# Delta-rule attention and two expert layers: keys and queries turned from the token layout, beta loaded once by rows, lengths read off the Gram's diagonal

## The diff under test

Keys and queries are no longer loaded a second time in a padded layout; TensorE turns them by 64-column matmuls from the rows by token, slot by slot. Beta is loaded once for all groups, by rows of 32 tokens in the layout of the inversion problems, from ScalarE's queue. The squared lengths are read from the diagonal of the Gram blocks, and the chain of 8 small operations on them runs on VectorE right before each inversion. Values have two buffers, and some tiles lie elsewhere. The Gram products of group g+2 are split around the read of the deltas.

```diff
-UPDATE0 = (13, 14)
-SUBTRACT1 = (17, 18)
-NORMS = (8, 9, 10, 11, 22, 23, 24, 25, 26, 27, 28, 29)
-LATE_NORMS = tuple(range(BLK - 1 - len(NORMS), BLK - 1))
+UPDATE0 = (14, 15)
+SUBTRACT1 = (18, 19)
...
-        TURN, WIDE, COMPOSE = PAIRS // 4, SLOTS // 8, 4
+        TURN, WIDE, COMPOSE = TURNS, TURNS, 4
...
+        diagonal = l_prob[:].rearrange("q i j -> q (i j)")[:, 0:BLK * BLK:BLK + 1]
...
             def load_k(g):
                 load(k_in, g, k_rows[g % AHEAD], k_loaded[g % AHEAD])
-                load(beta_in, g, b_raw[g % AHEAD], k_loaded[g % AHEAD])
 
             def body(g, par, nxt, nxt2):
-                if nxt2:
-                    sp.wait_ge(made, after("kt", g + 1, TURN - 1))
-                    load_pad(k_tokens, g + 2, k_pad, kp_loaded)
+                if nxt2 and g > 0:
+                    sp.wait_ge(upd_done, TURNS * g)
+                    load_k(g + 2)
+                if nxt:
                     if g > 0:
-                        sp.wait_ge(upd_done, TURNS * g)
-                        load_k(g + 2)
+                        sp.wait_ge(resid_ready, TURNS * g)
+                    load(v_in, g + 1, v_raw[1 - par], v_loaded[1 - par])
...
-                if nxt:
-                    sp.wait_ge(resid_ready, TURNS * g + TURNS)
-                    load(v_in, g + 1, v_raw, v_loaded)
                 if nxt2:
                     sp.wait_ge(made, after("qt", g + 1, TURN - 1))
-                    load_pad(q_tokens, g + 2, q_pad, qp_loaded)
-
-            load_pad(k_tokens, 0, k_pad, kp_loaded)
+                    load(q_in, g + 2, q_rows, q_loaded)
+
             load_k(0)
-            load_pad(q_tokens, 0, q_pad, qp_loaded)
-            sp.wait_ge(made, after("kt", 0, TURN - 1))
-            load_pad(k_tokens, 1, k_pad, kp_loaded)
+            load(q_in, 0, q_rows, q_loaded)
             load_k(1)
-            load(v_in, 0, v_raw, v_loaded)
+            load(v_in, 0, v_raw[0], v_loaded[0])
             sp.wait_ge(made, after("qt", 0, TURN - 1))
-            load_pad(q_tokens, 1, q_pad, qp_loaded)
+            load(q_in, 1, q_rows, q_loaded)
...
             def lengths(g):
-                act.wait_ge(norm_step, NORM * g + 4)
-                act.activation(norm[:, 1], norm[:, 0], ACT.Sqrt).then_inc(length_done, 1)
+                act.wait_ge(prob_ready, g + 1)
+                act.activation(norm[:, 1], diagonal, ACT.Sqrt).then_inc(length_done, 1)
...
+            for h in range(2):
+                for x in range(2):
+                    for c in range(GROUP):
+                        for b in range(QUADS):
+                            first = h * HALF + x * BLK + c * PAIRS + b * QP
+                            act.dma_start(b_all[first:first + QP], beta_in[h ^ b, b, c, x]).then_inc(b_loaded, 16)
             keys(0, 0)
             lengths(0)
             queries(0)
             keys(1, 1)
-            lengths(1)
...
-            def norm_ops(g, par, i):
...
-                if i in (0, 2):
-                    ins = dve.tensor_tensor(square[:], k_raw[:, chunk], k_raw[:, chunk], ALU.mult)
-                if i in (1, 3):
-                    ins = dve.tensor_reduce(norm[:, 0, chunk], square[:], AX.X, ALU.add)
...
+            def norms(g, par):
+                def step(ins, n):
+                    ins.then_inc(norm_step, 1)
+                    dve.wait_ge(norm_step, NORM * g + n)
+
+                dve.wait_ge(length_done, g + 1)
+                step(dve.tensor_scalar(norm[:, 2], norm[:, 1], 1e-30, None, ALU.max), 1)
+                step(dve.reciprocal(norm[:, 3], norm[:, 2]), 2)
+                step(dve.tensor_tensor(norm[:, 4], diagonal, norm[:, 3], ALU.mult), 3)
+                step(dve.tensor_tensor(norm[:, 5], norm[:, 4], norm[:, 1], ALU.add), 4)
+                step(dve.tensor_scalar(norm[:, 7], norm[:, 5], 0.5, 1e-6, ALU.mult, ALU.add), 5)
+                step(dve.reciprocal(norm[:, 6], norm[:, 7]), 6)
+                dve.wait_ge(b_loaded, 256)
+                step(dve.tensor_tensor(norm[:, 4], norm[:, 6], b_all[:, g], ALU.mult), 7)
+                step(dve.tensor_tensor(b_prob[:], norm[:, 4], norm[:, 6], ALU.mult), 8)
+                dve.transpose(length[:, par], norm[:, 7]).then_inc(norm_step, 1)
 
             def take_blocks(g, par):
                 dve.wait_ge(copied, after("kw", g, WIDE - 1))
                 dve.transpose(l_prob[:], gram[par][:, :, 0:BLK].rearrange("q p t -> q t p")).then_inc(prob_ready, 1)
-                dve.wait_ge(norm_step, NORM * g + NORM)
-                dve.transpose(b_prob[:], b_hat[:]).then_inc(prob_ready, 1)
+                norms(g, par)
...
-            def turn_pairs(kind, g, j, src):
-                out = bank(kind, g, j)
-                for i in range(4):
-                    pair = 4 * j + i
-                    mm = pe.transpose(out[:, i * 128:(i + 1) * 128], src[:, 2 * pair:2 * pair + 2].rearrange("q h d -> q (h d)"), ident[:])
-                mm.then_inc(made, 1)
...
+            def turn(kind, g, c, src):
+                out = [bank(kind, g, QUADS * c + b) for b in range(QUADS)]
                 for i in range(QP):
                     for b in range(QUADS):
                         for h in range(2):
...
+                            rows = tokens(h, b)
+                            mm = pe.matmul(out[b][feats(h), i * CHUNK:(i + 1) * CHUNK], src[rows, c * PAIRS + b * QP + i],
+                                           ident[rows, rows], start=True, stop=True)
+                        if i == QP - 1:
+                            mm.then_inc(made, 1)
...
                 if nxt2:
-                    pe.wait_ge(kp_loaded, 32 * (g + 2) + 32)
-                    turn_pairs("kt", g + 2, 0, k_pad)
-                    turn_pairs("kt", g + 2, 1, k_pad)
+                    pe.wait_ge(*k_there(g + 2))
+                    for c in range(GROUP):
+                        turn("kt", g + 2, c, k_rows[(g + 2) % AHEAD])
                 write(g, 1)
+                fill(g, 7)
                 if nxt2:
-                    turn_pairs("kt", g + 2, 2, k_pad)
-                    turn_pairs("kt", g + 2, 3, k_pad)
-                fill(g, 7)
+                    grams(g + 2, 0, par)
                 read_delta(g, 1)
                 grow(g, 1)
                 if nxt2:
-                    for c in range(GROUP):
-                        grams(g + 2, c, par)
+                    grams(g + 2, 1, par)
```

More of the change, by code:

```diff
@@ L72, in by_slot @@
             "(p h) (g c t) d -> h g c t p d", h=2, c=GROUP, t=CHUNK)
[L74 to L79, removed]
+    q_in, k_in, v_in = by_slot(q), by_slot(k), by_slot(v)
+    beta_in = beta.rearrange("b n s -> (b n) s").rearrange(
+        "(b i h) (g c x t) -> h b c x i g t", b=QUADS, h=2, c=GROUP, x=2, t=BLK)
     v3_in = v3.rearrange("(f p) m -> f p m", p=128)
@@ L96, in reuse @@
             return nc.alloc_sbuf_tensor_at(name, [128, *shape], F32, offset=at)
[L98 to L102, removed]
+        k_rows1, k_turned0, q_rows, d_prob = (
+            reuse("k_rows1", SLOTS, D), reuse("k_turned0", SLOTS, CHUNK), reuse("q_rows", SLOTS, D), reuse("d_prob", BLK, BLK))
+        k_rows0, gram0, l_prob, v_raw0 = (
+            reuse("k_rows0", SLOTS, D), reuse("gram0", SLOTS, CHUNK), reuse("l_prob", BLK, BLK), reuse("v_raw0", SLOTS, D))
+        k_rows = [k_rows0, k_rows1, sb("k_rows2", [128, SLOTS, D])]
+        k_turned = [k_turned0, sb("k_turned1", [128, SLOTS, CHUNK])]
+        gram = [gram0, sb("gram1", [128, SLOTS, CHUNK])]
+        v_raw = [v_raw0, sb("v_raw1", [128, SLOTS, D])]
         ident = sb("ident", [128, 128])
@@ L105, in attention @@
         earlier = sb("earlier", [128, CHUNK])
-        b_raw = [sb(f"b_raw{i}", [128, SLOTS]) for i in range(AHEAD)]
-        v_raw = sb("v_raw", [128, SLOTS, D])
-        norm = sb("norm", [128, 7, SLOTS])
+        b_all = sb("b_all", [128, GROUPS, BLK])
+        norm = sb("norm", [128, 8, BLK])
         length = sb("length", [128, 2, SLOTS])
-        b_hat = sb("b_hat", [128, SLOTS])
         q_turned = sb("q_turned", [128, SLOTS, CHUNK])
@@ L144, in attention @@
         consts_zero, consts, earlier_ready = sem("consts_zero"), sem("consts"), sem("earlier_ready")
-        pads_zero, tiles_zero = sem("pads_zero"), sem("tiles_zero")
+        tiles_zero, banks_zero = sem("tiles_zero"), sem("banks_zero")
         blocks_ready = sem("blocks_ready")
-        kp_loaded, qp_loaded, v_loaded = sem("kp_loaded"), sem("qp_loaded"), sem("v_loaded")
+        b_loaded, q_loaded, v_loaded = sem("b_loaded"), sem("q_loaded"), [sem(f"v_loaded{i}") for i in range(2)]
         k_loaded = [sem(f"k_loaded{i}") for i in range(AHEAD)]
@@ L167, in attention @@
         block = ctx.enter_context(nc.Block())
-        NORM = len(NORMS)
+        NORM = 9
         INV = 2 * (BLK - 1) + 2
@@ L201, in k_there @@
         def k_there(g):
-            return k_loaded[g % AHEAD], 256 * (g // AHEAD) + 256
+            return k_loaded[g % AHEAD], 128 * (g // AHEAD) + 128
         FOLDS, PLACES = 2 * FC + FC * FC, 11
```

(92 more changed lines are left out.)

13 lines of the change are left out of this document (1 added, 12 removed).

## What the kernel has to compute

```python
def _attn_ref(q, k, v, beta) -> np.ndarray:
    B, H, S, D = q.shape          # 4, 8, 768, 48
    k_n = k / (np.linalg.norm(k, axis=-1, keepdims=True) + 1e-06)
    state = np.zeros((B, H, D, D), dtype=np.float32)
    y = np.zeros_like(q)
    for t in range(S):
        kt, vt, bt = (k_n[:, :, t], v[:, :, t], beta[:, :, t, None])
        y[:, :, t] = np.einsum('bhd,bhde->bhe', q[:, :, t], state)
        v_old = np.einsum('bhde,bhd->bhe', state, kt)
        state = state + bt[:, :, :, None] * np.einsum('bhd,bhe->bhde', kt, vt - v_old)
    return y.astype(np.float32)
...
    x = np.ascontiguousarray(attn_out.transpose(0, 2, 1, 3)).reshape(B * S, H * D)
    x = _moe_ref(x=x, **moe_kwargs)
    return _moe2_ref(x=x, **moe2_kwargs)
```

## The kernel as it stood

| what | value |
|---|---|
| time, median of 3 runs | 2330.99 us (2329.94 to 2333.14) |
| the profiled execution's own time | 2332.02 us |
| its span | 2330.3 us |
| mean granted TensorE clock | 0.951 of full speed |
| TensorE busy | 2188.8 us (94%) |
| VectorE busy | 685.9 us (29%) |
| ScalarE busy | 510.6 us (22%) |
| GpSimd busy | 470.0 us (20%) |
| DMA packets | 160649, of which 129456 under 512 B |
| VectorE's squares of keys and their sums (24 operations in all) | 0.95 us each |
| first matmul of the expert stage | 416.5 us |

### Its profile

One profiled execution on the slowest core, in us unless ns is written; L12 is line 12 of the kernel. 1 busy time (PEld: TensorE's weight loads), 2 busy tenths in 40 slices (PEclk: granted clock), 3 DMA queues, 4 the chain that ended last, 5 costly groups with the idle time before them and its releaser, 6 DMA issues.

```text
span 2330.3 us, 41663 instructions
## 1 busy us (share of the span) xinstructions
PE 2188.8 (94%) x16734; PEld 1823.7 (78%) x16734; DVE 685.9 (29%) x1216; ACT 510.6 (22%) x940; POOL 470.0 (20%) x399
## 2 busy tenths in 40 slices
PE   4698887899999999999999999999999999999996
PEld 3576676688888888888888888887888888788885
DVE  6756674422222222212222222212221222211111
ACT  2343434111211211121121112112112111322221
POOL 1212224000211221121130123103112111422321
PEclk7688867899999999999999999999999999999998
DMA  8344421000200010020020001002000100100000
GB/s 145 58 85 69 67 51 50 28 20 9 63 9 9 24 44 9 5 63 9 9 58 10 9 18 54 9 5 63 9 9 27 41 9 5 55 14 13 14 20 20
DMA packets 160649, 74.95 MB, mean 32 GB/s; under 512 B 129456, under 2 KB 146864, under 8 KB 160560
## 3 DMA queue, kind: packets, MB, share of 16 engines
q1 hardware_dynamic: 158544, 68.91, 13.1%
q10 hardware_dynamic: 2016, 4.72, 0.6%
HBM read 67.22 MB, written 6.39 MB: 32 GB/s over the span
## 4 chain that ended last, share of the span: by engine, by line
PE 77%; DMA 2%; issue 1%; SPq 1%; DVE 1%; ACT 0%; POOL 0%; ACTq 0%; DVEq 0%; POOLq 0%
PE mbank L1167 32%; PE mbank L1181 32%; PE mbank L1338 8%; PE mbank L1353 4%; DMA stage<-in_moe_w_dram 2%; SPq L957 1%; DVE h_lo L1071 0%; POOL weights L1013 0%; ACT h_hi L1045 0%; DVE x_lo L1300 0%; DMA stage<-v3o 0%; ACT weights L1059 0%; ACT x_hi L1279 0%; DVE stage L1316 0%; ACT x_lo L1263 0%
## 5 line engine op out<-in xcount | busy, mean ns | idle before, releaser
L1167 PE MATMUL mbank<-x_hi,weights 128*128 x2304 | 713.2, 391 | 15.1 <-DVE h_lo L1071 13.5
L1181 PE MATMUL mbank<-h_hi,weights 128*128 128x512 f32 x2304 | 709.9, 389 | 0.0
L1071 DVE SCALAR_TENSOR_TENSOR h_lo<-mbank,h_hi 128x512 fp32r<-128x512 f32 x384 | 265.6, 692 | 974.7 <-ACT h_hi L1045 974.6
L1167 PEld LDWEIGHTS mbank<-x_hi,weights 128*128 128x128 f32 x2304 | 433.3, 188 | 108.5 <-DVE h_lo L1071 12.4
L1181 PEld LDWEIGHTS mbank<-h_hi,weights 128*128 128x128 f32 x2304 | 433.1, 188 | 90.2
L1045 ACT ACTIVATE h_hi<-mbank 128x512 fp32r<-128x512 f32 x384 | 229.5, 598 | 1203.6 <-PE mbank L1167 1203.6
L1167 PE MATMUL mbank<-x_lo,weights 128*128 x1152 | 449.9, 391 | 0.0
L1181 PE MATMUL mbank<-h_lo,weights 128*128 128x512 f32 x1152 | 448.4, 389 | 0.0
L1009 POOL TENSOR_TENSOR acc<-acc,scaled 128x512 f32 (+1 forms) x126 | 160.2, 1299 | 1009.2 <-DVE scaled L1088 1009.2
L1167 PEld LDWEIGHTS mbank<-x_lo,weights 128*128 128x128 f32 x1152 | 217.1, 188 | 45.3
L1181 PEld LDWEIGHTS mbank<-h_lo,weights 128*128 128x128 f32 x1152 | 216.4, 188 | 45.0
(11 more groups left out here) (129 smaller groups left out, 1289.5 us busy)
## 6 DMA issues: line engine op xcount, KB each, us to landing
stage<-in_moe_w_dram SPq DMA_DIRECT2D x64, 192.0 KB, 6.6
p_wide<-p_rows SPq DMA_DIRECT2D x48, 256.0 KB, 3.1
stage<-in_moe_w_dram SPq DMA_DIRECT2D x84, 128.0 KB
k_pad<-in_k_dram SPq DMA_DIRECT2D x12, 384.0 KB, 7.6
k_rows<-in_k_dram SPq DMA_DIRECT2D x48, 96.0 KB, 3.3
q_pad<-in_q_dram SPq DMA_DIRECT2D x12, 384.0 KB, 6.4
v_raw<-in_v_dram SPq DMA_DIRECT2D x48, 96.0 KB, 2.8
out_dram<-stage SPq DMA_DIRECT2D x24, 192.0 KB
```

The costliest lines, as they stand in the source:

```text
L1071: dve.scalar_tensor_tensor(h_lo[:, f % RING], banks[f % 2][:], 0.0, h_hi[:, f % RING].bitcast(F32), ALU.max, ALU.subtract).then_inc(low_h, 1)
L1167: mm = pe.matmul(banks[f % 2][:], w[:, k, f], x[:, tile], start=first, stop=(k == K - 1 and x is x_lo))
L1181: mm = pe.matmul(banks[2 + K * s + k][:], w[:, f, cols], h[:, f % RING], start=(f == 0 and w is w2_hi and h is h_hi), stop=(f == FC - 1 an ...
```

## Expected

The prediction counted only what shortens attention, ending near 415 us; the expert stages behind it are TensorE-bound and untouched. Start 15, later groups 6, Gram split 4, less 3 for the length chain: 22 us, so 2309 us, range 2297 to 2321.

## Timing with the edit

New time over old: 0.9956, so close to no change.

The changed kernel takes 2317.66 us, median of 6 runs (2316.93 to 2319.91), against 2330.07 us for the kernel before, median of 6 runs (2325.23 to 2333.14). The ratio is 0.9956 with a 95% interval of 0.9943 to 0.9968, that is 10.3 us less, between 7.5 and 13.3. The forecast was 22 us less, and the range ended at 2321 at the top and 2297 at the bottom.

The account below looks back on a forecast made before the run.

Parts of the forecast that it names:

- the largest term: Start of attention: SyncE's queue without second key load and beta issues lets the gate's load land near 54; 15 us won.
- The forecast second composition: Start of attention: TensorE's second composition starts near 60 instead of 75.35, after a first inverse handed out near 55 to 56.
- the size of the start: Start of attention: 15 us won by composition two, entered in full in the sum of 22 us.
- The 3 us that the prediction charged for the chain: Before each inverse: the length chain, 2.5 us with the square root's round trip, stands serially; 3 us charged in all.
- The gain of 6 us in the later groups: Later groups: VectorE loses 35.5 us of beta waits and 24 squares and sums; 5 to 6 us won from 255 to 365.
- most of VectorE's waiting is slack: Later groups: most of VectorE's beta waits and squares aren't on the path; between 200 and 255 us only some waits go.
- The 4 us from splitting the Gram's products: Gram work around the delta reads: saves TensorE's waits on two banks, about 1 us in each of four groups.
- "Even" for the small turns: Turning keys and queries: 64 small matmuls for 16 wide ones cost nothing extra, being bound by the copies.

## Afterwards

### Why the prediction was right about the sign and wrong about the size

**The main cause of what was measured is the earlier start of the attention stage, and in it the load of the gate's weights, last in SyncE's queue.** In the kernel before ScalarE waited 18.67 us for it, until 71.84 us, and held up VectorE and TensorE; in the changed kernel the copy runs at 52.68 us, because the old loads of beta and the second form of the keys are gone from that queue, and the first state update comes at 79.06 us, 9.8 us earlier. Moving only the gate's loads forward in the kernel before brought 9.6 us (6.1 to 12.8), as much as the whole change in its own comparison (10.3 us, 7.5 to 13.3). Delaying the same loads in the changed kernel by 24.5 us at the first update made it 7.5 us slower than the kernel before: 72% of a shift of the start reaches the end, by which 9.8 us are worth about 7.

Two runs say that the start is not all of it. With only the gate's loads held back until the first update came at 86.87 us, 2.0 us earlier than in the kernel before, 4.7 us of gain stayed (1.9 to 7.5); with beta's old loads put back in front of them, first update at 86.83 us, 7.9 us stayed (5.1 to 10.7). Less the 1.5 us that the last 2 us of start are worth at 72%, that leaves 3 to 6 us for the rest of the change. So by my estimate 4 to 7 of the 10.3 us are the start, and 3 to 6 the rest; the runs don't fix it closer.

Point by point:

- **That the start is the largest term was right**, and so was its mechanism: gate_raw was forecast to land near 54 us, and its copy ran at 52.68. The forecast second composition, near 60, came near 62.4, since the inverse was handed out at 59.0 and not at 55 to 56.
- **The step that failed first is the size of the start: 15 us forecast at the second composition and carried whole to the end, 9.8 at the first state update, and 4 to 7 at the end.** The composition itself was 12.9 us earlier, but the write of the deltas behind it waited 4.21 us for VectorE's subtraction. That one stands behind the chain of lengths of the next group, and in the chain two operations on 32 elements took 1.59 and 1.89 us beside GpSimd's masking of the gates, for about 0.2 us elsewhere. The 3 us that the prediction charged for the chain over the whole kernel were too little: in the first group alone, 61.13 to 66.56 us, it took 5.4 us, on the path.
- **The gain of 6 us in the later groups, from VectorE's removed wait and squares, was largely taken back by two new delays.** The wait of 35.5 us for beta went, and a wait of 53.2 us for the square root came: ScalarE has it in its program behind the query copies and the next group's block copies, and reaches it 12 to 14 us after VectorE asks. Besides, GpSimd's scaling of the next values, which the late loads of values had kept behind the subtractions, now met VectorE's steps ahead of the second chunk's subtraction: 8.84 us for 6.4 in three groups. With both moved out of the way the kernel took 2312.13 us, ratio 0.9926 (0.9910 to 0.9942), for the changed kernel's 0.9961 (0.9948 to 0.9975): 8 us. Which of the two held how much isn't settled: alone they read 6 and 6.8 us.
- **That most of VectorE's waiting is slack was right.** With the square root early, 38.8 of the 50.3 us of its wait turned into waits for TensorE.
- **The 4 us from splitting the Gram's products were there as a wait.** TensorE's wait for ScalarE's copies between the halves of the Gram, in groups 2 to 5, was 4.8 us in 4 times before and is gone after.
- **"Even" for the small turns was wrong, and so was their count.** The prediction put 64 small matmuls for 16 wide ones at nothing, "being bound by the copies"; the trace has 128 for 16. They are short, but each half of 64 fills both banks at once, so TensorE stands until ScalarE has copied them. From 90 us on, TensorE's waits for copies between the halves of a turn were 1.0 us in 4 times before and are 11.2 us in 9 after. In group 4, at nearly full granted clock, the turn of the queries up to the first product takes 4.71 us after (348.15 to 352.86) and 3.52 before (362.12 to 365.64). How much of it reaches the end no run shows. TensorE's waits from 90 to 420 us, first the kernel before, then the changed one (L657 and L618 are the turns, L669 the Gram's products):

```profile
PE bank L669 <- ACT gram L360: 4.8, 4, 1.2
PE bank L657 <- ACT q_turned L364: 1.0, 4, 0.2
...
PE bank L618 <- ACT q_turned L342: 6.2, 5, 1.3
PE bank L618 <- ACT k_turned L342: 5.0, 4, 1.3
```

- **The lead won in the middle groups is lost again in the last.** It is 16.9 us in group 3, and 10.1 at the first update of group 5; with the gate's loads held back it went from 2.0 up to 10.6 and down to 5.9. Of the loss about 1.6 us is GpSimd's scaling, which put the first query turn behind group 4's first update at 18.77 us and not at 17.13. From that turn to the first composition it took 15.74 us after and 9.79 before. TensorE's granted clock was lower there after than before, and it is only a part of the cause, as the windows below show.

These windows run from that query turn to the first update of group 5 (busy us of TensorE's matmuls and weight loads, VectorE, ScalarE and GpSimd; then the granted clock, the DMA share, GB/s). First the kernel before, and the kernel before with the gate's loads moved:

```profile
362.12:392.56 30.44, 22.36 (x731) 20.06 (x729) 9.86 (x9) 15.65 (x28) 14.74 (x7) 0.77 0.18 55
354.69:386.55 31.86, 26.56 (x729) 24.40 (x729) 10.72 (x14) 15.55 (x28) 14.73 (x7) 0.63 0.17 53
```

Then the changed kernel, and the changed kernel with the square root early:

```profile
348.15:382.48 34.33, 28.04 (x841) 25.58 (x841) 6.68 (x8) 15.28 (x27) 12.03 (x6) 0.60 0.15 49
346.54:379.42 32.88, 23.67 (x841) 21.82 (x841) 6.23 (x8) 15.28 (x27) 11.99 (x6) 0.74 0.16 51
```

At a granted clock of 0.74 the changed layout still took 32.88 us, and at 0.63 the old one 31.86. All eight traces of changed kernels took 32.3 to 36.2 us for this stretch, the two of the old layout 30.4 and 31.9. The extra 112 small matmuls of the turn lie in it.

**One thing the prediction left out: the change raised TensorE's granted clock early on.** From 40 to 100 us it was 0.60 in the kernel before and 0.66 with only the gate's loads moved, but 1.00 (2.4 GHz) in the changed kernel, and 1.00 also with its gate's loads held back. So the clock there goes with the new layouts and not with the start. The windows, in the order named (same columns):

```profile
40.00:100.00 60.00, 32.52 (x897) 28.94 (x884) 47.40 (x107) 14.41 (x29) 11.30 (x7) 0.60 0.57 110
40.00:100.00 60.00, 40.74 (x1279) 36.10 (x1273) 57.73 (x130) 18.68 (x39) 12.23 (x7) 0.66 0.65 126
40.00:100.00 60.00, 43.22 (x1386) 38.06 (x1379) 53.55 (x121) 19.66 (x38) 11.17 (x7) 1.00 0.27 63
40.00:100.00 60.00, 36.13 (x1150) 32.15 (x1149) 45.50 (x102) 16.26 (x32) 11.57 (x7) 1.00 0.23 53
```

Which part of them does it, and what share of the 3 to 6 us it brings, wasn't tested; the lead grew from group 0 to group 3 with the change (9.8 to 16.9 us, 2.0 to 10.6 with the loads held back) and hardly with the moved loads alone (5.2 to 5.6).

Left open: moving the gate's loads alone brought more time (9.6 us) than its lead of 5.2 to 5.9 us in the trace, while in the changed kernel a shift arrived by 72% only. The intervals of some 3 us to either side allow both.

### What to carry to other kernels

Ask first which load stands last in an in-order queue and which engine's program waits for it: here a two-line move of six small loads was worth as much as the rework of the whole stage's layouts. Before counting a removed wait as a gain, look for the next wait of the same engine, and for where in the other engine's program the new partner stands: VectorE's wait for a load became a longer wait for an operation that ScalarE had far back in its order. Before putting a change in the shape of matmuls down as even, look at where the engine stands between them: 128 small ones cost little by themselves, but two halves that each fill both banks made TensorE wait for nine copies. A buffer that lets a load come earlier also lets the work behind it start earlier, and it may then run beside work that it holds up.

### What the runs showed of the hardware

- **A long operation of GpSimd holds up a short one of VectorE as a whole.** A multiplication of 252 elements by VectorE took 2.86 us beside GpSimd's multiplication of 2.94 us, and 0.42 us without it; a scalar operation on 32 elements took 1.59 us in place of 0.18. The Trainium skill, "SBUF — State Buffer", section "SBUF: two separate sides", says that the port pair which the two engines share is an exclusive lock for the whole instruction, taken by VectorE's operations with two inputs in SBUF or in a two-port mode. The trace agrees: the small operation ends with the large one (at 337.39 us behind 337.12) and not in proportion to its size. A reciprocal passed: it took 0.35 us beside the masking, as elsewhere.
- **SyncE's issue time doesn't go with the bytes of a load.** Eight loads of keys, 96 KB each, took 5.9 us to issue at the least and 11.2 at the most; eight of beta, the same count of pieces with 4 bytes in place of 192, took 5.4 to 7.2 us. Beta by rows of 32, for all groups at once, took 6.25 us in 16 loads on ScalarE's queue.
- **The same kernel's executions differ.** In two traces of the changed kernel the start agreed within 0.2 us and group 2 differed by 6.7 us; the granted clock from 255 to 310 us was 0.80 in one and 0.73 in the other. For effects of some us a single trace shows mechanisms, not sums.
